# Top-32 attention with a gated product: the last searches and the comparisons with the 32nd value in alternation

### What is the reference?

```python
scores = scale * np.matmul(q, k.transpose(0, 1, 3, 2))
kth = np.partition(scores, -32, axis=-1)[..., -32:-31]
scores = np.where(scores >= kth, scores, -1000000000.0)
scores = scores - np.max(scores, axis=-1, keepdims=True)
attn = np.exp(scores)
attn = attn / (np.sum(attn, axis=-1, keepdims=True) + 1e-09)
x = np.matmul(attn, v)            # heads side by side: 2304 tokens x 512
out = ((x @ w_a) * (x @ w_b)) @ w_out
```

### What was edited?

The fourth search and the comparison are issued block by block. `find` gets an argument that names the blocks it searches. The instructions themselves, their number, operands and semaphores stay as they are; only their order on VectorE is another: it was search 0, search 1, comparison 0, comparison 1, and is search 0, comparison 0, search 1, comparison 1.

```diff
-            def find(u, r):
+            def find(u, r, tiles=(0, 1)):
                 nonlocal count
-                for j in range(2):
+                for j in tiles:
                     if r > 0:
                         dve.wait_ge(chain, taken[j])
...
-                find(s, 3)
-                below(s, 0)
-                below(s, 1)
+                for j in range(2):
+                    find(s, 3, (j,))
+                    below(s, j)
             invert(NU - 1)
```

### Where does the old version spend its time?

How to read it: one execution, slowest core, us unless ns; L and a number is a source line. 1 busy time by engine, 2 the same in 40 slices (tenths; PEclk the granted TensorE clock), 3 DMA queues, 4 the chain that set the end, 5 groups by cost and what they waited for, 6 DMA issues and landing times.

```text
span 901.7 us, 19246 instructions
## 1 busy us (share of the span) xinstructions
PE 830.7 (92%) x6664; PEld 744.1 (83%) x6664; DVE 777.1 (86%) x1668; ACT 614.2 (68%) x1328; POOL 472.4 (52%) x561
## 2 busy tenths in 40 slices
PE   4467678999999999999999999999999999999998
PEld 3355557998899999888999999888999998998897
DVE  3689999997989999989899999988999999997000
ACT  3577777777776777777777776786677777776322
POOL 1667764456545554565454555555454555555232
PEclk9985659999999999999999999999999999999999
DMA  4424651223352232233432322243333222321332
GB/s 111 122 91 131 200 183 52 83 61 87 92 126 66 66 98 74 66 89 94 110 82 76 98 66 65 66 110 86 92 84 102 70 66 71 93 62 54 100 96 75
DMA packets 133008, 81.48 MB, mean 90 GB/s; under 512 B 82224, under 2 KB 109872, under 8 KB 132912
## 3 DMA queue, kind: packets, MB, share of 16 engines
q1 hardware_dynamic: 132368, 80.12, 32.0%
q10 hardware_dynamic: 544, 0.13, 0.1%
HBM read 70.78 MB, written 9.44 MB: 89 GB/s over the span
## 4 chain that ended last, share of the span: by engine, by line
PE 62%; DVE 26%; issue 5%; ACT 4%; DMA 1%; POOL 1%; SPq 1%; ACTq 0%; POOLq 0%
PE ps L473 25%; PE ps L486 13%; DVE work L787 12%; DVE best L770 10%; PE ps L404 6%; PE ps L414 6%; PE ps L437 5%; DVE keep L802 3%; PE ps L363 3%; PE ps L376 2%; ACT k_t L543 1%; DMA k_rows<-in_k 1%; PE ps L429 1%; PE ps L384 1%; ACT scores L580 1%
## 5 line engine op out<-in xcount | busy, mean ns | idle before, releaser
L770 DVE MAX8 best<-work 128x8 f32<-128x576 f32 x432 | 316.7, 803 | 0.0
L707 POOL TENSOR_TENSOR scores<-scores,keep 128x576 f32<-128x576 f32 x144 | 216.4, 1523 | 89.9 <-DVE keep L802 89.9
L473 PE MATMUL ps<-x_hi,w_hi 128*128 128x256 f32 x864 | 250.4, 290 | 1.1 <-ACT x_lo L597 1.1
L473 PE MATMUL ps<-x_lo,w_hi 128*128 128x256 f32 x864 | 243.2, 282 | 0.0
L787 DVE MATCH_REPLACE8 work<-best,work 128x576 f32<-128x576 f32 x288 | 222.7, 798 | 0.0
L473 PE MATMUL ps<-x_hi,w_lo 128*128 128x256 f32 x648 | 182.7, 282 | 0.0
L473 PEld LDWEIGHTS ps<-x_hi,w_hi 128*128 128x128 f32 x864 | 162.8, 188 | 2.9 <-ACT x_lo L597 2.0
L473 PEld LDWEIGHTS ps<-x_lo,w_hi 128*128 128x128 f32 x864 | 162.9, 189 | 0.5
L717 POOL TENSOR_TENSOR h_lo<-ab,h_hi 128x256 fp32r<-128x256 f32 x108 | 79.7, 738 | 128.7 <-ACT h_hi L608 128.6
L572 ACT ACTIVATE scores<-scores,neg_max 128x576 f32<-128x576 f32 x144 | 112.1, 779 | 46.7 <-POOL scores L707 46.6
L713 POOL TENSOR_TENSOR ab<-ab 128x256 f32<-128x256 f32 x108 | 80.1, 742 | 114.1 <-ACT ab L603 111.6
(11 more groups left out here) (52 smaller groups left out, 1331.3 us busy)
## 6 DMA issues: line engine op xcount, KB each, us to landing
wo_lo<-x_scratch SPq DMA_DIRECT2D x108, 256.0 KB, 2.8
wb_lo<-x_scratch SPq DMA_DIRECT2D x108, 128.0 KB, 2.2
stage<-in_w SPq DMA_DIRECT2D x36, 256.0 KB, 2.7
q_rows<-in_q SPq DMA_DIRECT2D x142, 64.0 KB, 2.2
x_scratch<-wo_lo SPq DMA_DIRECT2D x18, 256.0 KB, 2.4
k_rows<-in_k SPq DMA_DIRECT2D x32, 128.0 KB, 2.4
v_rows<-in_v SPq DMA_DIRECT2D x32, 128.0 KB, 2.6
out<-stage SPq DMA_DIRECT2D x15, 256.0 KB, 2.6
```

Of the source, the lines that this page charges most:

```text
L473: last = mm(ps_ab[:, which, :], w, x[:, g % 2, kb, :], start=(kb == 0 and i == 0), stop=(kb == KB - 1 and i == 2))
L707: V.tensor_tensor(row, row, keep[:, j, :], ALU.add).then_inc(mask_done, 1)
L770: ins = V.max(best[:, u % 2, j, 8 * r:8 * r + 8], src)
```

### How long did it take before?

| | before |
|---|---|
| time, median of 3 | 904.0 us |
| time of the profiled execution | 903.46 us |
| its span | 901.7 us |
| TensorE matmul busy | 830.7 us (92%) |
| VectorE busy | 777.1 us (86%) |
| ScalarE busy | 614.2 us (68%) |
| GpSimd busy | 472.4 us (52%) |
| searches (`max`), all 576 | 316.7 + 105.4 us, about 800 ns each |
| additions of the mask, 144 | 216.4 us, 1523 ns each |

### Did it help?

Slower: a run takes 3.9% more time than it did.

| | before | after |
|---|---|---|
| time, median | 903.7 us (903.08 to 904.13) | 939.2 us (939.05 to 939.65) |
| span of the profiled execution | 901.7 us | 937.9 us |
| VectorE busy | 777.1 us | 825.3 us |
| TensorE matmul busy | 830.7 us | 843.5 us |
| GpSimd busy | 472.4 us | 462.3 us |

The kernel is slower by 3.9%: the ratio is 1.0394, with a 95% interval of 1.0376 to 1.0412. With a fourth execution of the kernel before, its median is 903.7 us instead of 904.0 us. The number of instructions is the same, 19,246.

What follows compares the result with a forecast made beforehand. VectorE was taken to set the pace, with TensorE nearly as full: 61 us added over 72 units, 30 us absorbed by waits and some 3 us back from the earlier mask, about +28 us, giving 932 us, range 910 to 950 us.

Steps and rivals of the forecast that it cites:

- VectorE sets the pace: From first comparison (28.9 us) to last (828.4 us), VectorE has little idle time; its largest wait is 41.2 us for row sums.
- a comparison waits for the running GpSimd operation: On VectorE, a comparison meeting a GpSimd operation waits for its end, while searches keep their 0.7 us.
- the hold: Second comparison comes 0.7 us into the mask addition of 1.4 to 1.5 us and waits some 0.7 us.
- The size per unit: VectorE loses about 0.85 us per unit, 0.7 plus 0.1 to 0.2 us; 61 us over 72 units.
- the two dependencies: Each comparison directly follows the search it depends on, exposing about 0.1 us each time; 0.1 to 0.2 us per unit.
- What the slack absorbs: VectorE's 41.2 us of row-sum waits absorb 30 us of the added time, mostly in the middle, not early or late.
- the earlier first mask: First mask released one search (0.7 us) earlier, so GpSimd starts its first addition earlier; some 3 us come back.
- The strongest way to a faster kernel: Second comparison avoids waiting, row-sum chain 0.6 us shorter, waits shrink about 8 us: 896 us; faster by over 0.2%: 0.11.

### Why was the prediction right, and what was off in its sum?

The prediction was a slower kernel, 932 us in a range of 910 to 950 us; it measured 939.2 us, 35.5 us above 903.7 us.

**Main cause.** With search, comparison, search, comparison, the second comparison of a unit no longer starts just ahead of GpSimd's first mask addition but, in 62 of the 72 units, inside it (mostly 0.6 us into it), and VectorE stands still until that addition of 1.42 us is over. In a late unit the comparison then occupies VectorE for 1.03 us instead of 0.43 us. When GpSimd was made to start the addition only after both comparisons, the same alternating order took 916.1 us, with both comparisons at 0.52 us. When the old order was kept and only one search was put between the two comparisons, the time was 938.4 us, nearly all of the loss without any alternation of dependent instructions.

**That VectorE sets the pace while the units run: right.** The last comparison starts 37.0 us later (28.3 to 865.4 us against 28.9 to 828.4 us), and the span grows by 36.2 us. TensorE shows it as idle time; these are busy times per stretch in the changed kernel (stretch, its length, then PE, PEld, DVE, ACT and POOL busy with the number of instructions, granted clock, DMA share, GB/s):

```profile
300.00:400.00 100.00, 93.42 (x790) 83.28 (x789) 99.36 (x202) 67.92 (x150) 48.33 (x61) 1.00 0.27 73
500.00:600.00 100.00, 95.39 (x782) 85.31 (x780) 99.36 (x201) 68.20 (x150) 47.52 (x61) 1.00 0.26 71
700.00:800.00 100.00, 94.41 (x765) 83.57 (x764) 99.37 (x201) 67.81 (x151) 47.45 (x61) 1.00 0.25 69
```

VectorE is now nearly full (99.4 of 100 us) in stretches in the middle as well, where it had been 98.4 us (300 to 400) and 97.5 us (500 to 600); TensorE, 97.3, 98.3 and 100.0 us before in these three, has fallen to 93.4, 95.4 and 94.4 us. The granted clock in them is 1.00 in both kernels, 2.4 GHz, so it has no part in this.

**That a comparison waits for the running GpSimd operation: right.** The prediction read it from one pair of comparisons of 1.44 us that had met a product on GpSimd. With the comparison in the form that also writes an accumulator, all 144 took 811 to 816 ns, even inside an addition; so the hold belongs to the fast form, 0.52 us undisturbed. This is what the Trainium skill states in "SBUF — State Buffer", section "Who interferes with whom": VectorE and GpSimd share one pair of ports, the pair is taken for a whole instruction, and a `tensor_scalar` can enter a two-port mode that needs it, but not in the form that also writes out its accumulator. The runs agree in what they can show, which is who waits and not by which port: 1.03 us on VectorE with an addition in the way, 0.43 us without, and no effect on the accumulator form. Searches (0.66 us from start to start, with or without an addition running) are not held either.

**The size per unit: right in most units, as a sum of two errors that cancel.** Forecast was 0.85 us, 0.7 us for the hold and 0.1 to 0.2 us for the two dependencies of a comparison on the search right in front of it. A late unit grew from 10.54 to 11.42 us, by 0.88 us, and 0.85 us of that lie between the start of the fourth search and the next unit's first: 0.60 us of hold and about 0.25 us of dependencies (0.12 us twice). The hold is smaller than forecast and the dependencies cost more. The dependencies are a cost of their own: with the alternating order and GpSimd waiting for both comparisons, no comparison is held by an addition, and the kernel still took 916.1 us. The old order with the same wait on GpSimd took 905.2 us, so some 11 us are left for the dependencies. The forecast did not hold for the first nine units. There GpSimd runs a subtraction on weights that had held the first comparison for about 0.6 us before the change and holds the second one for 0.23 us after it; a unit became 0.12 us shorter, 11.05 us.

**What the slack absorbs: the term that was mis-sized.** The prediction took 61 us of added VectorE time, let 30 us of it vanish in the 41.2 us that VectorE waited for row sums, and gave 3 us back for the earlier first mask. Measured are 48.2 us more busy time and 5.1 us of gaps, 53.3 us. Of these the comparisons are 37 us and the dependencies the rest, 16 us. The waiting fell from 41.2 to 23.6 us, so 17.6 us were absorbed and not 30; the sum of 35.7 us is what the span grew by (36.2 us). The reason is where the waits stand: 9.6 us of them came in the first two units and did not shrink, and the rest in only 18 of the other 70. Ten of these 18 waits, of 0.6 to 1.3 us, are gone, and the other eight became 0.6 to 1.4 us shorter. In the 33rd unit, for example, the wait went from 2.49 to 1.54 us, although each of the 13 units since the wait before it in the changed kernel had lost some 0.9 us. So a wait takes up about one unit's loss, and the time lost in the units without a wait stays lost. The smaller total, 53 instead of 61 us, comes in the main from comparisons that had been held before the change as well, 21 of them at a cost of about 10 us. It hid part of the error: 8 us too much work stood against 12 us too much absorbed. What the earlier first mask gave back by itself was not measured.

**The strongest way to a faster kernel, 896 us, did not happen.** It needed the second comparison to slip in beside the addition and a shorter chain to the row sums. The one form of comparison that does run beside an addition is slower by itself and gave 942.1 us. The chain was worth little too: starting the masks 0.4 us later in the old order cost 1.4 us.

### What carries over to other kernels?

Before you interleave two streams of VectorE work that GpSimd consumes, look at what GpSimd will be running when each fast elementwise VectorE instruction starts; here an instruction of 0.43 us became 1.03 us because its predecessor had released GpSimd too early. Keep such short instructions together and let the consumer start after the last of them: delaying GpSimd cost 1.4 us in the old order and won back 23.1 us in the new one. And where an instruction needs the result of the one directly in front of it, expect some extra time (0.12 us here), and put independent work between them if that work doesn't open a gap for the other engine.

### What did the runs show of the hardware that was not expected?

A comparison that was held ended 0.31 to 0.33 us after the end of the GpSimd operation that it had met. That is so for all 80 in the changed kernel and all 20 in the kernel before that started 0.25 us or more ahead of that end, whether the operation was an addition, a product or a subtraction, and whether the comparison had started 0.05 us or 1.16 us into it. One that started at the very beginning of an addition in the changed kernel, and that addition:

```profile
409.16 1.65 DVE L802 TENSOR_SCALAR keep<-scores,best 128x576 f32<-128x576 f32 x1
409.07 1.43 POOL L707 TENSOR_TENSOR scores<-scores,keep 128x576 f32<-128x576 f32 x1
```

So it does not matter how much of it could have been done before: arriving earlier only means waiting longer, and the run with one search between the comparisons, whose second comparison came 0.51 us into the addition instead of 0.62 us, lost as much as the changed kernel although it exposed no dependency.

The hold works the other way round, too. In the kernel before, the first addition started while the second comparison ran and took about 1.64 us instead of 1.42 us; when GpSimd waited for both comparisons, it took 1.42 us.

The form that writes its accumulator needed 812 ns where the plain one needs 520 ns, on the same 128 x 576 elements, plus a read of 83 ns that overlaps the next search.
